# Separate load semaphores for queries, keys and row ends, and nine opening products, in a fused attention and expert kernel

## The chip, the core and the metric

The kernel runs on one core of a Trainium2 chip. The time is the device time of one launch in microseconds (us), from the first instruction to the end; lower is better. Six kinds of queue matter: TensorE (PE; its weight loads are shown as PEld), VectorE (DVE), ScalarE (ACT), GpSimd (POOL), SyncE (SP) and the DMA queues that SP and ACT issue to.

## What is computed

A causal block attention over 4 batches x 8 heads x 576 positions x 64 features, then a two-layer network on the 2304 tokens, then a gated mixture of eight experts. Only the attention is touched here:

```python
def _attn_ref(q, k, v):
    scores = scale * np.matmul(q, k.transpose(0, 1, 3, 2))
    mask = block_i >= block_j            # blocks of 64 positions
    scores = np.where(mask, scores, -1000000000.0)
    scores = scores - np.max(scores, axis=-1, keepdims=True)
    attn = np.exp(scores)
    attn = attn / (np.sum(attn, axis=-1, keepdims=True) + 1e-09)
    return np.matmul(attn, v)
...
x = _moe_ref(x=x, **moe_kwargs)          # softplus(x @ w_in) @ w_out
return _moe2_ref(x=x, **moe2_kwargs)     # gated choice of one of 8 experts
```

## The kernel before

The 32 heads are taken as 16 pairs (`PAIRS`). One pair's queries, keys and values lie side by side, two heads of 64 features in 128 columns. The 576 positions are four full blocks of 128 rows and a tail of 64 rows, the ends. The attention runs in a software pipeline over pairs: while pair p is scored, the probabilities of pair p-1 are turned and mixed with values, and the queries and keys of pair p+1 are turned.

Each engine has its instructions written by hand in one block, and waits on semaphores; nothing reorders them.

- **SP** (`load_qk`, L187 to L197) issues, for each pair, two DMAs of 128 KB and one of 32 KB (the ends, both heads) for queries, then the same three for keys. Pair 0's keys are issued by ACT instead (L422, L424). Then come values (L203, L206), two halves of the first weight matrix into `stage` (L214), and from pair 2 on loads that wait until their buffer has been read. `q_nat`, `k_nat` and `v_nat` have two buffers each, by the pair's parity.
- All six DMAs of a pair add 16 to one semaphore, `qk_loaded[p % 2]`.
- **PE** first waits for the identity matrix, then runs `WARM_FIRST` products of the identity with itself (L381), whose results nobody reads. It then turns pair 0: `turn_qk` transposes the four query blocks (L316), the four key blocks (L316) and the ends of both (L310) into two PSUM banks that alternate. `turn_qk` waits at its start, for "q" only, on the load semaphore at 96 per use, and for each name on its bank (`bank_free`). The pair loop of PE follows, each pair with its scores (L330, L336), turns of probabilities (L349) and mixing (L361, L373).
- **DVE** copies turned queries and keys to `qT` and `kT` (L559, L561, L563, L564); the scores wait for the last of these. It masks (L515, L525) and takes the negated maxima (L518, L527, L529), and inverts the sums (L538, L539).
- **ACT** takes the exponentials (L442), and copies turned probabilities to `probsT` (L451, L458). The exponential of a row of pair p overwrites the row of pair p-1, so it waits until PE has turned that.
- **POOL** scales the probabilities by the inverse (L264) and, once per pair, splits half a weight matrix from `stage` into a rounded part and a rest (L275, L277). For pair 0 it splits first and then scales. PE turns a block of probabilities only when it has been scaled (`turn_probs`, semaphore `probs_scaled`).

Most of the rest of the launch, from about 207 us on, is the network and the experts. They start from what the attention has stored, and the change touches none of their code.

Of the kernel before, what the change touches and what calls it, by code (L numbers as in the profile page):

```python
# [23 lines left out]
P = 128  # L24
# [5 lines left out]
NOWHERE = 1 << 20  # L30
WARM_FIRST, WARM_FEED = 5, 6
GROUP = 32
# [81 lines left out]
def attention(nc, qf, kf, vf, w_in, w_out, w_gate, w_skip, x_heads, ident, win, wout, x_raw, router,  # L114
# [3 lines left out]
    with own:  # L118
# [21 lines left out]

        names = ("qk_loaded_0", "qk_loaded_1", "v_loaded_0", "v_loaded_1", "scores_ready", "masked", "max_ready",
                 "probs_ready", "inverse_ready", "probs_scaled", "turned_ready", "copied_by_scalar", "copied_by_vector",
# [4 lines left out]
        w_loaded = (s["weights_loaded_0"], s["weights_loaded_1"])  # L147
        qk_loaded = (s["qk_loaded_0"], s["qk_loaded_1"])
        v_loaded = (s["v_loaded_0"], s["v_loaded_1"])
# [36 lines left out]
        def _(sp):  # L186
            def load_qk(p):  # L187
                if p > 1:
                    sp.wait_ge(s["turned_ready"], turned_count(p - 3, "ends"))

                for nat, src in ((q_nat, qf), (k_nat, kf)) if p > 0 else ((q_nat, qf),):
                    for two in range(2):
                        sp.dma_start(nat[:, p % 2, 0:FULL, two, :],
                                     src[2 * p + two, 0:FULL * P, :].rearrange("(c p) d -> p c d", p=P))\
                          .then_inc(qk_loaded[p % 2], 16)
                    sp.dma_start(nat[0:TAIL, p % 2, FULL, :, :],
                                 src[2 * p:2 * p + 2, FULL * P:S, :].rearrange("a p d -> p a d")).then_inc(qk_loaded[p % 2], 16)  # L197

# [95 lines left out]
        def _(pe):  # L294
# [7 lines left out]
            def turn_qk(p, name):  # L302
                step = p - 1
                if name == "q":
                    pe.wait_ge(qk_loaded[p % 2], 96 * (p // 2 + 1))
                bank_free(step, name)
# [113 lines left out]
        def _(act):  # L420
            for two in range(2):
                nc.scalar.dma_start(k_nat[:, 0, 0:FULL, two, :], kf[two, 0:FULL * P, :].rearrange("(c p) d -> p c d", p=P))\  # L422
                    .then_inc(qk_loaded[0], 16)
            nc.scalar.dma_start(k_nat[0:TAIL, 0, FULL, :, :], kf[0:2, FULL * P:S, :].rearrange("a p d -> p a d"))\  # L424
                .then_inc(qk_loaded[0], 16)
            nc.scalar.preload_act_table_set("natural_log_exp_and_others")
# [843 lines left out]
```

## Time and profile before

| what | us |
|---|---|
| median of 3 runs | 746.22 |
| lowest and highest | 746.01 and 746.48 |
| the profiled execution's own time | 746.75 |
| its span in the profile | 745.0 |
| PE busy in the span | 678.5 (91%) |
| PE weight loads busy | 528.8 (71%) |
| DVE busy | 431.9 (58%) |
| ACT busy | 399.5 (54%) |
| POOL busy | 158.8 (21%) |

The whole attention takes about 207 of the 745 us. The profile divides the span into 40 slices of 18.6 us; PE is busy for six tenths of the first slice and nine tenths or more of nearly all the others up to the experts. The granted clock of TensorE stands at nine tenths or more from the first slice on, up to the change from the network to the experts. The mean share of the DMA engines is 0.9 in the first slice and about one half over the next ten.

A row of the timeline merges instructions of one line that follow each other: it gives the start of the first, the time until the end of the last, and how many there are. Where a bracket stands behind it, the engine was idle before it for so long, until what is named. The duration of one matmul contains a fixed part in which the next one already runs, so starts stand closer together than durations.

### The profile page before, as it was taken

The numbers are of one execution on the slowest core, as the hardware profiler recorded it, in microseconds if no ns is written. First come the engines' busy times: TensorE is split into PE (matmuls) and PEld (weight loads), VectorE is DVE, ScalarE is ACT, GpSimd is POOL, SyncE is SP. The second block draws the span as 40 slices with busy tenths as digits, with TensorE's granted clock in tenths as the row PEclk, the third lists the DMA queues.
The fourth block names the chain that finished last, engine by engine and source line by source line (L and its number), as shares of the span: only waits on it lengthen the run. The fifth ranks groups of instructions, "written<-read, shape, count | busy, mean of one in ns | idle before, by whom it ended". The sixth has DMA issues, their size and how long they took to land.

```text
span 745.0 us, 12825 instructions
## 1 busy us (share of the span) xinstructions
PE 678.5 (91%) x3994; PEld 528.8 (71%) x3994; DVE 431.9 (58%) x1032; ACT 399.5 (54%) x975; POOL 158.8 (21%) x217
## 2 busy tenths in 40 slices
PE   6999999999989999999999999999999999308894
PEld 4565555565579898888988898898889898205452
DVE  4676666766466676667666665765676566401222
ACT  3667676667565656565656565566566655201110
POOL 2867667676500000001000100100010001100000
PEclk9999999999999999999999999999999999658998
DMA  9454755553110002000200020002001000166841
GB/s 199 109 152 138 181 150 132 158 132 106 48 59 1 1 0 86 1 1 10 84 0 0 8 84 0 0 1 84 0 12 43 0 0 3 49 207 229 261 143 37
DMA packets 79851, 54.20 MB, mean 73 GB/s; under 512 B 61256, under 2 KB 64328, under 8 KB 79808
## 3 DMA queue, kind: packets, MB, share of 16 engines
q1 hardware_dynamic: 74992, 49.02, 22.5%
q10 hardware_dynamic: 3040, 3.32, 1.6%
q0 software_dynamic: 1776, 1.33, 0.6%
q8 instruction: 22, 0.36, 0.2%
q14 instruction: 21, 0.17, 0.1%
HBM read 41.83 MB, written 16.14 MB: 78 GB/s over the span
## 4 chain that ended last, share of the span: by engine, by line
PE 56%; DVE 6%; issue 3%; DMA 3%; ACT 2%; ACTq 2%; DVEq 0%; POOL 0%; POOLq 0%
PE hidden L820 9%; PE hidden L822 8%; PE hidden L821 8%; PE rows_out L835 8%; PE rows_out L833 8%; PE rows_out L834 8%; PE expert_out L940 3%; DMA tile_x<-x_sorted 2%; PE tile_hidden L922 2%; PE turned_y L844 1%; DVE log L1095 1%; DVE g L1096 1%; DVE series L1092 1%; PE misc L853 1%; ACTq L1039 1%
## 5 line engine op out<-in xcount | busy, mean ns | idle before, releaser
L820 PE MATMUL hidden<-x_high,w_in_high 128*128 (+1 forms) x384 | 132.9, 346 | 6.5 <-DVEq L1098 6.0
L822 PE MATMUL hidden<-x_high,w_in_low 128*128 (+1 forms) x384 | 129.5, 337 | 0.0
L821 PE MATMUL hidden<-x_low,w_in_high 128*128 (+1 forms) x384 | 129.3, 337 | 0.0
L964 ACT ACTIVATE mag<-hidden 128x384 f32<-128x384 f32 x96 | 47.1, 491 | 151.7 <-PE hidden L822 151.5
L835 PE MATMUL rows_out<-w_out_high,g_low 128*128 128x512 f32 x288 | 114.1, 396 | 0.0
L833 PE MATMUL rows_out<-w_out_high,g_high 128*128 128x512 f32 x288 | 113.4, 394 | 0.4 <-DVE g_low L1105 0.4
L834 PE MATMUL rows_out<-w_out_low,g_high 128*128 128x512 f32 x288 | 113.4, 394 | 0.0
L779 POOL DMA_INDIRECT x_sorted<-y,slot x18 | 19.3, 1071 | 420.9 <-DVE slot L1147 417.2
L820 PEld LDWEIGHTS hidden<-x_high,w_in_high 128*128 128x128 f32 x384 | 72.1, 188 | 15.3 <-DVEq L1098 8.5
L442 ACT ACTIVATE probs<-scores,neg_max 128x128 f32<-128x128 f32 (+3 forms) x128 | 67.0, 530 | 22.1 <-DVE neg_max L518 18.3
L264 POOL TENSOR_SCALAR probs<-probs,inverse 128x128 f32<-128x128 f32 (+3 forms) x128 | 65.6, 531 | 53.6 <-DVE inverse L539 53.6
L821 PEld LDWEIGHTS hidden<-x_low,w_in_high 128*128 128x128 f32 x384 | 72.2, 188 | 2.5
L1105 DVE TENSOR_TENSOR g_low<-g,g_high 128x384 fp32r<-128x384 f32 x96 | 53.5, 558 | 34.6 <-DVE g L1096 34.6
L822 PEld LDWEIGHTS hidden<-x_high,w_in_low 128*128 128x128 f32 x384 | 72.1, 188 | 0.0
L1090 DVE TENSOR_SCALAR small<-u 128x384 uint32<-128x384 f32 x96 | 34.4, 358 | 62.7 <-ACT u L966 61.9
L1095 DVE COPY_PREDICATED log<-small,series 128x384 f32<-128x384 uint32 x96 | 57.8, 602 | 16.9 <-DVE series L1092 16.9
L835 PEld LDWEIGHTS rows_out<-w_out_high,g_low 128*128 128x128 f32 x288 | 54.1, 188 | 12.5
L833 PEld LDWEIGHTS rows_out<-w_out_high,g_high 128*128 128x128 f32 x288 | 54.1, 188 | 9.2 <-DVE g_low L1105 0.8
L834 PEld LDWEIGHTS rows_out<-w_out_low,g_high 128*128 128x128 f32 x288 | 54.1, 188 | 8.9
L349 PEld LDWEIGHTS turned<-ident,probs 128*128 128x128 f32 x320 | 33.4, 140 | 37.2 <-issue 20.3
L349 PE MATMUL turned<-ident,probs 128*128 128x128 f32 x320 | 51.9, 285 | 5.9 <-ACT probsT L451 5.3
L1092 DVE SCALAR_TENSOR_TENSOR series<-square,u 128x384 f32<-128x384 f32 x96 | 53.4, 556 | 4.9
(151 smaller groups left out, 1052.8 us busy)
## 6 DMA issues: line engine op xcount, KB each, us to landing
w<-in_moe_w_dram SPq DMA_DIRECT2D x12, 1024.0 KB, 8.6
x_heads<-x_pair SPq DMA_DIRECT2D x16, 288.0 KB, 2.1
x_raw<-x_heads SPq DMA_DIRECT2D x6, 768.0 KB, 5.6
out_dram<-y SPq DMA_DIRECT2D x6, 768.0 KB, 4.0
q_nat<-in_q_dram SPq DMA_DIRECT2D x32, 128.0 KB, 2.6
v_nat<-in_v_dram SPq DMA_DIRECT2D x32, 128.0 KB, 2.4
stage<-in_moe_w_in_dram SPq DMA_DIRECT2D x8, 512.0 KB, 4.1
stage<-in_moe_w_out_dram SPq DMA_DIRECT2D x8, 512.0 KB, 3.8
```

The lines of the kernel that those rows point to most:

```text
L264: nc.gpsimd.tensor_scalar(to, to, inverse[:, i, two:two + 1], 1.0, ALU.mult, ALU.mult)\
L349: last = nc.tensor.transpose(to[0:kr, n * P:n * P + P], rows[:, P * c:P * c + kr], ident[:])
L442: last = nc.scalar.activation(to, scored, ACT.Exp, bias=neg_max[:, i, two:two + 1], accum_out=sums[:, i, two:two + 1])
L820: nc.tensor.matmul(o, win["high"][:, k, cols], high, start=(k == 0), stop=False)
L821: nc.tensor.matmul(o, win["high"][:, k, cols], low, start=False, stop=False)
L822: last = nc.tensor.matmul(o, win["low"][:, k, cols], high, start=False, stop=(k == K - 1))
L833: nc.tensor.matmul(o, high, wout["high"][:, f, :], start=(f == 0), stop=False)
L834: nc.tensor.matmul(o, high, wout["low"][:, f, :], start=False, stop=False)
L835: last = nc.tensor.matmul(o, low, wout["high"][:, f, :], start=False, stop=(f == F - 1))
L1092: step.then(nc.vector.scalar_tensor_tensor(series[:], square[:, b, :], REST, u[:, b, :], ALU.add, ALU.mult))
L1095: step.then(nc.vector.copy_predicated(log[:, b, :], small[:], series[:]))
L1105: nc.vector.tensor_tensor(g_low[:, f % RING, :], g[:, f % 2, :], g_high[:, f % RING, :], ALU.subtract)\
```

## The change

It has three parts.

1. `qk_loaded_0` and `_1` become six semaphores: one for each parity for queries, for keys and for the ends. The two large DMAs of the queries add 32 to the first, those of the keys 32 to the second, and the two small DMAs (query ends, key ends) 32 to the third. Which engine issues them, and in which order, stays.
2. `turn_qk` waits in each of its three uses, each time for its own semaphore at 32 per use, where it waited once, ahead of the queries, for all six DMAs.
3. `WARM_FIRST` is 9 and not 5: PE runs four more products ahead of the first turn.

```diff
-WARM_FIRST, WARM_FEED = 5, 6
+WARM_FIRST, WARM_FEED = 9, 6
...
-        qk_loaded = (s["qk_loaded_0"], s["qk_loaded_1"])
+        q_loaded = (s["q_loaded_0"], s["q_loaded_1"])
+        k_loaded = (s["k_loaded_0"], s["k_loaded_1"])
+        ends_loaded = (s["ends_loaded_0"], s["ends_loaded_1"])
...
-                for nat, src in ((q_nat, qf), (k_nat, kf)) if p > 0 else ((q_nat, qf),):
+                for nat, src, loaded in ((q_nat, qf, q_loaded), (k_nat, kf, k_loaded)) if p > 0 else ((q_nat, qf, q_loaded),):
                     for two in range(2):
                         sp.dma_start(nat[:, p % 2, 0:FULL, two, :],
                                      src[2 * p + two, 0:FULL * P, :].rearrange("(c p) d -> p c d", p=P))\
-                          .then_inc(qk_loaded[p % 2], 16)
+                          .then_inc(loaded[p % 2], 16)
                     sp.dma_start(nat[0:TAIL, p % 2, FULL, :, :],
-                                 src[2 * p:2 * p + 2, FULL * P:S, :].rearrange("a p d -> p a d")).then_inc(qk_loaded[p % 2], 16)
+                                 src[2 * p:2 * p + 2, FULL * P:S, :].rearrange("a p d -> p a d")).then_inc(ends_loaded[p % 2], 16)
...
             def turn_qk(p, name):
                 step = p - 1
-                if name == "q":
-                    pe.wait_ge(qk_loaded[p % 2], 96 * (p // 2 + 1))
+                loaded = {"q": q_loaded, "k": k_loaded, "ends": ends_loaded}[name]
+                pe.wait_ge(loaded[p % 2], 32 * (p // 2 + 1))
                 bank_free(step, name)
...
-                    .then_inc(qk_loaded[0], 16)
+                    .then_inc(k_loaded[0], 16)
             nc.scalar.dma_start(k_nat[0:TAIL, 0, FULL, :, :], kf[0:2, FULL * P:S, :].rearrange("a p d -> p a d"))\
-                .then_inc(qk_loaded[0], 16)
+                .then_inc(ends_loaded[0], 16)
```

PE's instructions at the start of the program, before. The names in brackets are the semaphores that a row waits for; `ident_ready` is the identity matrix, `copied_by_vector` counts DVE's copies out of the banks.

```order
1 L381 MATMUL scores<-ident 128x128 [waits ident_ready]
2 L381 MATMUL scores<-ident 128x128 x4
3 L316 MATMUL turned<-ident,q_nat 128x128 [waits qk_loaded_0]
4 L316 MATMUL turned<-ident,q_nat 128x128 x3
5 L316 MATMUL turned<-ident,k_nat 128x128 x4
6 L310 MATMUL turned<-ident,q_nat 128x64 [waits copied_by_vector]
7 L310 MATMUL turned<-ident,k_nat 128x64
8 L330 MATMUL scores<-kT,qT 128x128 [waits copied_by_vector]
```

The same place in the changed kernel (its lines stand two further down):

```order
1 L383 MATMUL scores<-ident 128x128 [waits ident_ready]
2 L383 MATMUL scores<-ident 128x128 x8
3 L318 MATMUL turned<-ident,q_nat 128x128 [waits q_loaded_0]
4 L318 MATMUL turned<-ident,q_nat 128x128 x3
5 L318 MATMUL turned<-ident,k_nat 128x128 [waits k_loaded_0]
6 L318 MATMUL turned<-ident,k_nat 128x128 x3
7 L312 MATMUL turned<-ident,q_nat 128x64 [waits copied_by_vector,ends_loaded_0]
8 L312 MATMUL turned<-ident,k_nat 128x64
9 L332 MATMUL scores<-kT,qT 128x128 [waits copied_by_vector]
```

Four products are new ahead of the turns, and the keys' turn and the ends' turn have a wait for a load of their own. Each product of fp32 data counts as two steps in the trace. The other engines issue the same instructions in the same order.

## Rows read from the trace of the kernel before

**Rows 1.** Windows: stretch, length, busy PE PEld DVE ACT POOL, PEclk, DMA share, GB/s.

```profile
12.00:25.00 13.00, 9.36 (x57) 4.99 (x58) 8.96 (x22) 8.86 (x32) 10.28 (x13) 1.00 0.78 198
25.00:200.00 175.00, 170.63 (x1275) 103.42 (x1272) 115.00 (x289) 118.54 (x364) 120.40 (x164) 1.00 0.50 133
```

**Rows 2.** Timeline of PE, 1 to 15 us: start, duration, engine, line, operation, count.

```profile
1.59 2.51 PE L381 MATMUL scores<-ident 128*128 128x128 f32 x10 [1.59 <-POOL ident L259]
5.97 1.11 PE L316 MATMUL turned<-ident,q_nat 128*128 128x128 f32 x4 [1.87 <-DMA k_nat<-in_k_dram]
6.88 1.06 PE L316 MATMUL turned<-ident,k_nat 128*128 128x128 f32 x4
...
8.98 2.93 PE L330 MATMUL scores<-kT,qT 64*128 64x128 f32 x12 [0.64 <-DVE kT L564]
...
13.77 1.13 PE L330 MATMUL scores<-kT,qT 64*128 64x512 f32 x4 [1.08 <-ACT probs L442]
```

**Rows 3.** Timeline of DVE, 7 to 20 us.

```profile
7.12 0.69 DVE L559 TENSOR_SCALAR qT<-turned 128x512 f32<-128x512 f32 x1 [5.44 <-PE turned L316]
7.98 0.69 DVE L561 COPY kT<-turned 128x512 f32<-128x512 f32 x1 [0.16 <-PE turned L316]
...
10.74 0.31 DVE L515 MEMSET scores<- 64x128 f32 x2 [1.81 <-PE scores L330]
...
19.07 0.31 DVE L515 MEMSET scores<- 64x128 f32 x2 [0.85 <-PE scores L330]
```

**Rows 4.** Second query load and last key load of pair 0: issue, and landing.

```profile
L193 SPq DMA_DIRECT2D q_nat<-in_q_dram x1: 496/496/496, 1.3 to 1.3; - x1
...
DMA to landing us min/median/max: 3.4/3.4/3.4
...
L424 ACTq DMA_DIRECT2D k_nat<-in_k_dram x1: 720/720/720, 1.9 to 1.9; - x1
...
DMA to landing us min/median/max: 4.0/4.0/4.0
```

**Rows 5.** Durations of single forms, in the head, then at 100 to 112 us.

```profile
L316 PE MATMUL turned<-ident,k_nat x4: 421/421/422, 6.9 to 7.5; 128*128 128x128 f32 x4
...
L330 PE MATMUL scores<-kT,qT 64*128 64x384 f32 x4 | 1.5, 844 | 0.0
...
L330 PE MATMUL scores<-kT,qT 64*128 64x384 f32 x4 | 0.9, 534 | 0.0
...
L316 PE MATMUL turned<-ident,q_nat 128*128 128x128 f32 x4 | 0.6, 273 | 0.0
```

**Rows 6.** Timeline of PE, 18 to 23 us.

```profile
18.05 0.93 PE L330 MATMUL scores<-kT,qT 64*128 64x128 f32 x8 [1.19 <-ACT probs L442]
18.91 1.12 PE L349 MATMUL turned<-ident,probs 128*128 128x128 f32 x6
...
22.00 0.52 PE L349 MATMUL turned<-ident,probs 128*128 128x128 f32 x3 [1.12 <-ACT probsT L451]
22.35 0.60 PE L316 MATMUL turned<-ident,q_nat 128*128 128x128 f32 x4
```

**Rows 7.** Timeline of POOL, 14 to 31 us.

```profile
14.85 2.35 POOL L277 TENSOR_TENSOR w_in_low<-stage,w_in_high 128x1024 fp32r<-128x1024 f32 x1
17.69 2.75 POOL L264 TENSOR_SCALAR probs<-probs,inverse 128x128 f32<-128x128 f32 x6 [0.49 <-DVE inverse L539]
...
28.56 2.74 POOL L264 TENSOR_SCALAR probs<-probs,inverse 128x128 f32<-128x128 f32 x6 [2.29 <-DVE inverse L539]
```

**Rows 8.** Timeline of ACT, 21 to 22 us.

```profile
21.03 0.47 ACT L442 ACTIVATE probs<-scores,neg_max 128x256 f32<-128x256 f32 x1
```

**Rows 9.** A pause of PE in the timeline, and windows at 638 to 640.5 us.

```profile
215.56 0.44 PE L820 MATMUL hidden<-x_high,w_in_high 128*128 128x384 f32 x1 [1.62 <-DVEq L1098]
...
638.00:639.00 1.00, 0.49 (x8) 0.19 (x8) 0.00 (x0) 0.36 (x1) 0.00 (x0) 1.00 1.01 391
...
640.00:640.50 0.50, 0.46 (x4) 0.49 (x4) 0.00 (x0) 0.00 (x0) 0.00 (x0) 0.83 0.00 0
```

More of the change, by code:

```diff
@@ L139, in attention @@
         mixed = ps(own, "mixed", [P, 2, BANK])
-        names = ("qk_loaded_0", "qk_loaded_1", "v_loaded_0", "v_loaded_1", "scores_ready", "masked", "max_ready",
+        names = ("q_loaded_0", "q_loaded_1", "k_loaded_0", "k_loaded_1", "ends_loaded_0", "ends_loaded_1", "v_loaded_0", "v_loaded_1", "scores_ready", "masked", "max_ready",
                  "probs_ready", "inverse_ready", "probs_scaled", "turned_ready", "copied_by_scalar", "copied_by_vector",
```

## The prediction

> **What bounds the kernel now.** I read three views in this order: the stages by windows, the timeline of each engine over the first 29 us, and the loads of pair 0 from issue to landing.
>
> The windows tell that TensorE (PE) sets the pace from 25 us on: 170.63 us busy of 175, while ScalarE (ACT), VectorE (DVE) and GpSimd (POOL) are busy 115 to 120 us [rows 1]. From 12 to 25 us it is not so: PE 9.36 of 13, POOL 10.28 [rows 1]. A head that ends earlier moves everything behind it by the same amount; nothing later has slack that could absorb it. So the question is when the PE-bound stretch begins, which is about 22 us in.
>
> The timeline shows the head. PE runs its five products from 1.59 to 4.10, idles, turns queries from 5.97 and keys from 6.88, and starts scoring at 8.98 [rows 2]. DVE copies queries at 7.12, keys at 7.98, and begins the maxima at 10.74 [rows 3]. The release at 5.97 is the last load: the 64 key rows, issued by ACT at 1.93, 4.0 us to landing, so 5.93. The second query load was issued at 1.3 and took 3.4 us: 4.7 [rows 4]. The wait on 96 waits for all six.
>
> The rows also show two speeds of PE. A 64x384 score takes 844 ns in the head and 534 later, a transpose 421 and 273 [rows 5]; the four transposes of keys take 1.06 us at 6.88, four of queries 0.60 at 22.35 [rows 2, 6]. Take the last one's own duration off and the steps between starts are (1.06-0.42)/3 = 0.213 and (0.60-0.27)/3 = 0.109 us: a factor of two, the levels 1.2 and 2.4 GHz. The head, scores included, runs at the lower one, though the page prints the granted clock as full from the start.
>
> **The change part by part.**
>
> *Four more products ahead.* Five products are ten PE steps (x10). Four more are eight steps, 8 x 0.213 = 1.70 us. They end at 4.10 + 1.70 = 5.80; the last starts at 5.39, and the next step can start at 5.60. PE idles from 4.10 to 5.97, so they are nearly hidden, but they take more than the new wait leaves: queries are there at 4.7, and PE is now late by itself. If they stayed at five, turning could begin at 4.7.
>
> *Queries without keys.* The first transpose goes from 5.97 to 5.60. The last of the four starts at 5.97+1.11-0.42 = 6.66 now, and then at 5.60+3x0.213 = 6.24: 0.42 earlier. The second large key load, which is issued like the query load, is there before 5.93, ahead of the keys' turn at 6.45; the ends are there at 5.93, ahead of theirs. So at the lower clock alone the scores start at 8.98-0.42 = 8.56.
>
> *The clock.* PE will be busy without a pause from 1.59 to beyond 7. In the kernel before it was busy 2.5 us, idle, 2.4 us, idle 0.64, and the scores behind that were still at the lower clock [rows 2, 5]. I expect full clock no later than the scores, and likely around the first transposes. If it comes there: last query transpose starts at 5.50+0.33 = 5.83, ends 6.10, DVE starts 0.04 later at 6.14, the key copy 0.69 later at 6.83 (the query copy at 7.12 takes that long [rows 3]; the keys' transposes end earlier, at 5.83+4x0.109+0.27 = 6.54), and the scores 8.98-7.98 = 1.00 after that: 7.83, 1.15 earlier. From score to maxima takes 10.74-8.98 = 1.76 at the lower clock and 19.07-18.05 = 1.02 for the same two score tiles at full clock [rows 2, 3, 6], 0.74 less. So the maxima start between 0.42+0.74 = 1.16 and 1.15+0.74 = 1.89 us earlier, and 0.42 if the clock does not come.
>
> *What is late next: POOL.* POOL splits the first weights from 14.85 for 2.35 us, to 17.20. Their load is issued by SP behind the other loads and depends on nothing that the change moves. POOL starts scaling pair 0's probabilities at 17.69, when the inverse is there [rows 7]. With the inverse over 1 us earlier, POOL starts at 17.20: 0.49 earlier, no more. PE's first six turns of probabilities start at 18.91 and end at 20.03 [rows 6], the last four behind POOL's fourth scaling; they then end at 19.54. ACT may overwrite the row only when it has been turned; it starts that exponential at 21.03 now [rows 8], and with 0.05 from PE to ACT then at 19.60. Gain there: 1.43 us. Right behind it ACT copies the first turned block, which frees PE's bank for the turns at 22.00, released by that copy [rows 6], so these move by the same 1.43. POOL idles 2.29 us before it scales the next pair [rows 7], so it does not hold PE back again. Thus the gain is the smaller of what the head gives (1.16 to 1.89) and 1.43. I take the cap, since full clock by the first transposes gives 1.89 and it needs only three quarters of that.
>
> *Waits added.* Keys and ends of 16 pairs now wait for a load too: 32 more waits on PE, with the rest of PE's queue behind each and DVE's copies waiting for that. All their loads have landed by then; only the instruction is left. I take zero: the turn of queries already waits for a load and a bank, and stands 0.35 us behind three transposes, where three steps of 0.109 are 0.33 [rows 6]. That leaves 0.02 at most; the other end, 0.05 us each, half a step, would be 1.6 us and eat the gain. SP and ACT issue the same loads in the same order, with other semaphores: zero. Queries of later pairs wait for less, but landed long before in both: zero.
>
> Sum: -1.43 + 0 = -1.43. The profiled execution took 746.75 (745.0 span), 0.53 above the median of 746.22; by the median the forecast is 746.22-1.43 = **744.8 us**. A gain of 0.19% stands right at 0.2% (1.49 us), about what a measurement of this kernel can tell from no change.
>
> **The rivals.**
>
> *Clock comes late.* PE goes over from products to transposes at 5.6. If the transposes do not bring up the clock, PE is in effect unloaded until the scores and those run at the lower clock as now. For it: the transposes from 5.97 to 7.94 did not bring it up. Against: later transposes run at full step among the scores [rows 6], and the products ahead are now 1.7 us longer. Gain 0.42: 745.8. The Trainium skill, TensorE: Matmul & The Clock Gate, Part 4 (PE-mode transpose), says that "HAM K=8/8 doesn't engage for transpose-mode"; by that rule it is this rival, and the sum above would be too large by 1.0.
>
> *The cap is looser.* If the order between POOL, PE and ACT around 19 us bends so that ACT waits less than I think, up to the head's 1.89 gets through: 744.3. For it: POOL's fourth scaling, not its fifth, is what ACT's row needs, and every handover there was estimated to 0.05. Against: the turned row and the bank behind it are two waits in series, and both come from POOL.
>
> *The clock falls again: slower.* With full clock early, PE finishes the first scores at about 9.7 and the next queries' turn at 10.3, then pauses for ACT to 13.77-1.89 = 11.9 (the fourth score tile waits for an exponential that moves with the maxima). That pause is 1.6 us where it was 1.08 [rows 2]. For it: after a stretch with PE busy 0.49 of 1.00 us, the granted clock fell at 640.3. Against: a pause of 1.62 us at 215.56 brought no fall [rows 9]. If it falls and stays low from 12 to 25 us, PE's 9.36 us of work there grow by between 0.58 of themselves (844 against 534 [rows 5]) and all: 5.4 to 9.4, of which PE's idle 3.64 (13-9.36) takes in at most that. Lost: 1.8 to 5.7; net -0.1 to +3.8, the middle +1.9: 748.1, slower. It decides once more than the 1.9 us of the head is lost; a short fall ends between 745 and 747.
>
> *Waits cost.* 32 x 0.05 = 1.6, net +0.2: 746.4. Nothing in the rows shows such a cost.
>
> *The change does not act.* If PE already had the queries at 5.97 for another reason, nothing would move: 746.2. Against: the landing at 5.93 and the release at 5.97 fit to 0.04. I give it no share of its own beside the last two.
>
> **How the numbers follow.** Chances: forecast and near it (744.6 to 745.2) 0.58; looser cap (744.2 to 744.6) 0.14; late clock 0.12; fall again 0.10 (0.06 of it within the range, 0.04 above); waits cost or nothing acts 0.06. Range: 744.2, a little under the looser cap's 744.3, to 746.4, the bound of the waits; what is left out is the long fall (0.04) and the edges, under 2 in 10. Faster by over 0.2% is below 744.73: the looser cap and 0.24 of the forecast's 0.58, since 744.8 lies at the edge, together 0.38. Slower by over 0.2% (above 747.7): 0.04, the long fall. Within: 0.58.
>
> **What would show it.** In the changed profile: 18 steps of products from 1.59 to about 5.5 without a gap behind them; first transposes at 5.4 to 5.6; four query transposes in 0.6 to 0.7 us (right) or 1.1 (late clock); DVE's maxima at 8.9 to 9.6; POOL's scaling at 17.2 right behind the split; ACT's 128x256 exponential at 19.6; the pairs behind it 1.4 us earlier, with the same spacing from pair to pair. Wrong: 64x512 scores in the next tile at the lower clock, a pair longer than before, or POOL starting later than 17.2.

## The result and the profile after

| what | before | after |
|---|---|---|
| median of 8 runs, us | 746.85 | 743.55 |
| lowest and highest | 745.88 and 748.25 | 743.07 and 746.03 |
| ratio, with 95% interval | | 0.9962 [0.9947, 0.9977] |
| the profiled execution's own time | 746.75 | 745.36 |
| its span | 745.0 | 743.5 |
| PE, PEld, DVE, ACT, POOL busy | 678.5, 528.8, 431.9, 399.5, 158.8 | 680.2, 530.0, 433.6, 399.4, 158.8 |

The medians lie 3.3 us apart, 0.4%. The forecast was 744.8, a gain of 1.43, with 744.2 as the lowest end of the range: the result lies below it. The two profiled spans lie only 1.5 us apart, so the profile of one execution shows less than half of the gain in the medians; the interval of the ratio goes from 1.7 to 4.0 us. The sections below say where those 1.5 us come from, and why the medians show more.

**The head.** The long stretch of [rows 1], after:

```profile
25.00:200.00 175.00, 171.12 (x1280) 103.70 (x1279) 114.30 (x288) 118.74 (x364) 120.16 (x164) 1.00 0.49 133
```

PE still bounds the long stretch, with 0.49 us more work in it. The timeline of PE, 1 to 24 us, which answers to [rows 2, 6]:

```profile
1.59 4.21 PE L383 MATMUL scores<-ident 128*128 128x128 f32 x18 [1.59 <-POOL ident L261]
5.60 1.06 PE L318 MATMUL turned<-ident,q_nat 128*128 128x128 f32 x4
6.45 1.06 PE L318 MATMUL turned<-ident,k_nat 128*128 128x128 f32 x4
...
8.56 1.57 PE L332 MATMUL scores<-kT,qT 64*128 64x128 f32 x12 [0.60 <-DVE kT L566]
...
16.90 0.93 PE L332 MATMUL scores<-kT,qT 64*128 64x128 f32 x8 [1.19 <-ACT probs L444]
...
18.56 0.44 PE L351 MATMUL turned<-ident,probs 128*128 128x128 f32 x2 [0.74 <-POOL probs L266]
19.47 0.66 PE L351 MATMUL turned<-ident,probs 128*128 128x128 f32 x4 [0.47 <-POOL probs L266]
...
21.62 0.60 PE L318 MATMUL turned<-ident,q_nat 128*128 128x128 f32 x4
```

Products end at 5.80, turns start at 5.60 and 6.45 and still take 1.06 us each, and the scores start at 8.56: up to here the head at the lower clock, as worked out. The twelve score steps then take 1.57 us where they took 2.93 [rows 2]: the clock came between the turns and these. But the turn of the third pair's queries, 22.35 before [rows 6], is at 21.62: 0.73 earlier, and not 1.43. What lies between is DVE's and POOL's. DVE, the addition and the inverse after the first six sums, in the kernel before:

```profile
17.21 0.16 DVE L538 TENSOR_SCALAR sums_eps<-sums 128x6 f32<-128x6 f32 x1
17.40 0.19 DVE L539 RECIPROCAL inverse<-sums_eps 128x6 f32<-128x6 f32 x1
```

DVE after, the masks with which the maxima start [rows 3], a copy, the same two, and the masks of the second pair:

```profile
9.59 0.31 DVE L517 MEMSET scores<- 64x128 f32 x2 [1.09 <-PE scores L332]
...
15.19 0.68 DVE L563 COPY kT<-turned 128x512 f32<-128x512 f32 x1
...
16.05 1.41 DVE L540 TENSOR_SCALAR sums_eps<-sums 128x6 f32<-128x6 f32 x1
17.50 0.19 DVE L541 RECIPROCAL inverse<-sums_eps 128x6 f32<-128x6 f32 x1
...
18.34 0.31 DVE L517 MEMSET scores<- 64x128 f32 x2
```

POOL after, which answers to [rows 7]:

```profile
13.97 1.04 POOL L277 CAST w_in_high<-stage 128x1024 fp32r<-128x1024 f32 x1 [12.43 <-DMA stage<-in_moe_w_in_dram]
15.09 2.34 POOL L279 TENSOR_TENSOR w_in_low<-stage,w_in_high 128x1024 fp32r<-128x1024 f32 x1
17.79 4.08 POOL L266 TENSOR_SCALAR probs<-probs,inverse 128x128 f32<-128x128 f32 x8 [0.35 <-DVE inverse L541]
```

DVE reaches the addition 1.16 us earlier (16.05, not 17.21), the whole gain of the head. Then this operation on six columns takes 1.41 us instead of 0.16, until 17.46. POOL's subtraction ends at 15.09 + 2.34 = 17.43. So the inverse comes 0.10 later than before, and POOL starts at 17.79, not at 17.20: 0.35 us behind its own subtraction, and that itself ends 0.23 later than the 17.20 of [rows 7], since the load into `stage` landed later in this execution.

ACT's exponential that was at 21.03 [rows 8] is the third of a row without a pause, and the first of them waits for maxima of DVE. Before:

```profile
20.33 0.37 ACT L442 ACTIVATE probs<-scores,neg_max 128x128 f32<-128x128 f32 x1 [1.24 <-DVE neg_max L518]
```

and after:

```profile
19.60 0.37 ACT L444 ACTIVATE probs<-scores,neg_max 128x128 f32<-128x128 f32 x1 [0.41 <-DVE neg_max L520]
...
20.30 0.47 ACT L444 ACTIVATE probs<-scores,neg_max 128x256 f32<-128x256 f32 x1
```

All are 0.73 earlier, and so are DVE's masks of the second pair, which stood at 19.07 [rows 3]. These tell which path ends last. Before, the masks waited for PE's scores, which started at 18.05 [rows 6]. After, the scores start at 16.90, 1.15 earlier, so the masks could start at 17.92; but DVE is still busy then with what stands behind the held addition, and starts them at 18.34 with no pause ahead. So 1.15 came in, 0.42 was lost in DVE's own queue, and 0.73 is left. From these masks to the turn of the third pair's queries it is 3.28 us before, and 3.27 or 3.28 in every other profile but that of split_quarters (3.47). POOL's path ends just ahead of DVE's: PE's first six turns of probabilities, one row of six in [rows 6], now stand in two parts, each released by POOL, and end at 20.13, where ACT starts at 20.30.

**A second place, at 74 to 106 us.** POOL converts one half matrix per pair; from the third to the eighth conversion it does so 0.73 or 0.74 earlier than before. From the ninth on it is 1.46 or 1.47 earlier. POOL before:

```profile
93.40 1.04 POOL L275 CAST w_in_high<-stage 128x1024 fp32r<-128x1024 f32 x1
...
106.04 1.04 POOL L275 CAST w_out_high<-stage 128x1024 fp32r<-128x1024 f32 x1
```

POOL after:

```profile
92.67 1.04 POOL L277 CAST w_in_high<-stage 128x1024 fp32r<-128x1024 f32 x1
...
104.58 1.04 POOL L277 CAST w_out_high<-stage 128x1024 fp32r<-128x1024 f32 x1
```

One pair took 12.64 us, where all others of both kernels behind the third take 11.90 to 11.92. The lead to it stands in the issues of SP, before:

```profile
73.97 0.36 SPq L223 DMA_DIRECT2D x_heads<-x_pair  x1
77.92 0.39 SPq L246 DMA_DIRECT2D x_raw<-x_heads  x1
...
86.94 0.43 SPq L223 DMA_DIRECT2D x_heads<-x_pair  x1
```

and after:

```profile
73.23 0.36 SPq L225 DMA_DIRECT2D x_heads<-x_pair  x1
75.52 0.38 SPq L248 DMA_DIRECT2D x_raw<-x_heads  x1
...
85.15 0.36 SPq L225 DMA_DIRECT2D x_heads<-x_pair  x1
```

Once in this stage, when 4 of the 16 pairs are stored, SP waits for a store to land, since it then loads the first network tile `x_raw` from what was stored (`p == JP + 1`, and `JP` is 4). It is the fourth store; the expectations below call it that of the eighth pair, which is a miscount. That store took 3.9 us before and 2.3 after. All later loads stand behind that wait, and the next store with them: it is issued 12.97 us after the fourth before, 11.92 after, and it lands in 5.2 and 3.7 us. ACT needs that next store landed before it overwrites `x_pair` (`copy_left`), and all exponentials stand behind. The row of ACT in the kernel before, which has no counterpart after:

```profile
92.26 0.37 ACT L466 COPY x_pair<-mixed 128x256 f32<-128x256 f32 x1 [2.20 <-DMA x_heads<-x_pair]
```

What differs at the store shows in the DMA view of 73 to 79 us (GB/s in 40 slices of 0.15 us, then packets, MB and share of 16 engines of the code fetches), before:

```profile
GB/s 328 410 410 219 137 27 0 0 0 0 0 109 292 323 399 369 369 93 0 0 0 0 15 0 15 15 15 31 15 15 0 0 0 0 0 0 0 0 0 31
...
q8 instruction: 1, 0.02, 1.7%
```

and after:

```profile
GB/s 27 27 0 0 0 0 0 292 353 415 353 399 154 109 0 0 0 0 0 0 0 0 0 41 113 82 133 41 113 174 236 256 297 410 410 389 430 369 430 369
...
q8 instruction: 1, 0.02, 1.0%
```

The store moves its bulk in about 1.1 us in both (slices 11 to 17, and 7 to 13). Before, a trickle of 15 to 31 GB/s follows from 76.3 to 77.5. A fetch of 16 KB of code lies in this stretch in both. It takes 1.7% of 16 x 6 us = 1.6 us of one DMA engine before, 1.0% = 0.96 us after. In the trace it begins at 74.76 before, 0.79 us after the store was issued and in the middle of its bulk, and at 75.03 after, 1.80 us after the issue and behind the bulk. Fetches of 8 KB on another queue are over before the store is issued in both (from 73.42 before and 72.66 after, 0.31 us each).

### The profile page after: what moved, and what is told of

Read it like the earlier page. It is cut to its first block, busy times and chain, and to the rows that moved or that the text cites. A ratio compares the mean times of both kernels' runs of the same rounds, so it can differ in the third digit from the quotient of the medians.

```text
span 743.5 us, 12872 instructions
## 1 busy us (share of the span) xinstructions
PE 680.2 (91%) x4002; PEld 530.0 (71%) x4002; DVE 433.6 (58%) x1032; ACT 399.4 (54%) x975; POOL 158.8 (21%) x217
## 4 chain that ended last, share of the span: by engine, by line
PE 57%; DVE 6%; issue 3%; ACT 2%; DMA 2%; ACTq 1%; DVEq 0%; POOL 0%; POOLq 0%
PE hidden L822 9%; PE hidden L824 8%; PE hidden L823 8%; PE rows_out L837 8%; PE rows_out L835 8%; PE rows_out L836 8%; PE expert_out L942 3%; PE tile_hidden L924 3%; DMA tile_x<-x_sorted 1%; PE turned_y L846 1%; DVE log L1097 1%; DVE g L1098 1%; DVE series L1094 1%; PE misc L855 1%; ACTq L1041 1%
## 5 line engine op out<-in xcount | busy, mean ns | idle before, releaser
L444 ACT ACTIVATE probs<-scores,neg_max 128x128 f32<-128x128 f32 (+3 forms) x128 | 67.0, 530 | 21.1 <-DVE neg_max L520 17.2
L837 PEld LDWEIGHTS rows_out<-w_out_high,g_low 128*128 128x128 f32 x288 | 54.1, 188 | 12.5
```

The lines of the kernel that those rows point to most:

```text
L444: last = nc.scalar.activation(to, scored, ACT.Exp, bias=neg_max[:, i, two:two + 1], accum_out=sums[:, i, two:two + 1])
L837: last = nc.tensor.matmul(o, low, wout["high"][:, f, :], start=False, stop=(f == F - 1))
```

## The experiments

Each ratio is to the kernel before on the same chip. The two rows "shown" are those of the result. Of the others, four kernels at a time share a chip and its runs of before: 746.65 us for the first four, 746.74 for the next, 746.98 for the last (medians of 29, 32 and 24 runs). A ratio rests on 6 to 12 runs of its kernel. "Store" is when the fourth pair's store is issued, the best single mark of what the head gave, since all pairs between have the same length. "Landing" is from there to the load of `x_raw` where SP waits for it. "Pair" is the long one, by POOL's conversions. "Fetch" is the start of the 16 KB of code, counted from the store's issue.

| run | ratio, 95% interval | store | landing | fetch | pair | span |
|---|---|---|---|---|---|---|
| before, shown | | 73.97 | 3.95 | +0.79 | 12.64 | 745.0 |
| before_again | one run, 745.35 | 75.00 | 4.14 | +0.86 | 12.52 | 743.6 |
| products_only | 0.9990 [0.9977, 1.0003] | 73.34 | 4.09 | +0.80 | 13.00 | 742.2 |
| semaphores_only | 0.9976 [0.9964, 0.9988] | 73.90 | 2.13 | +2.26 | 11.91 | 740.6 |
| after, shown | 0.9962 [0.9947, 0.9977] | 73.23 | 2.29 | +1.80 | 11.91 | 743.5 |
| after_again | 0.9976 [0.9961, 0.9991] | 73.42 | 2.14 | +1.80 | 11.91 | 741.5 |
| waits_only | 0.9978 [0.9963, 0.9992] | 75.12 | 2.14 | +2.61 | 11.92 | 742.9 |
| after_shifted | 0.9959 [0.9946, 0.9971] | 73.25 | 2.40 | -0.12 | 11.92 | 741.6 |
| tile_later | 0.9999 [0.9987, 1.0011] | 74.89 | no wait | +0.88 | 11.92 | 744.3 |
| split_later | 0.9987 [0.9972, 1.0003] | 73.54 | 4.07 | +3.44 | 12.51 | 742.5 |
| after_third | 0.9954 [0.9938, 0.9970] | 73.00 | 2.28 | +1.80 | 11.91 | 744.2 |
| after_tile | 0.9951 [0.9936, 0.9966] | 72.90 | no wait | +0.18 | 11.91 | 742.1 |
| split_tile | 0.9959 [0.9945, 0.9973] | 72.56 | no wait | -0.35 | 11.91 | 741.1 |
| split_quarters | 0.9959 [0.9946, 0.9973] | 72.78 | 2.47 | -0.19 | 11.91 | 743.6 |

### The parts apart, on one chip

The first kernel is the one before, unchanged.

> The kernel before, unchanged, for a second profile. Theory H (the head decides): turns of queries at 5.97, maxima at 10.74, POOL's first scaling at 17.7, as in the first profile. Theory L (late stores decide): in the first profile ACT waited 2.2 us for a store of the pair buffer at 92 us and one pair took 12.64 us where all others took 11.91; if that belongs to the kernel, it is there again at the same pair; if it is an accident of one execution, all pairs from 3 to 15 take 11.91 or another one is hit.

Store at 75.00, 1.03 later than in the profile that the prediction rested on. It also had a long pair (12.52). The difference to the profile shown ahead begins in the head, with the clock. Here the first 64x512 scores, 1.13 us in [rows 2], take 2.08:

```profile
13.85 2.08 PE L330 MATMUL scores<-kT,qT 64*128 64x512 f32 x4 [0.81 <-ACT probs L442]
```

Nine products, and the old semaphore:

```diff
-WARM_FIRST, WARM_FEED = 5, 6
+WARM_FIRST, WARM_FEED = 9, 6
```

> Nine products, but one load semaphore as before. Theory H: turns start at about 5.97 as before (products end at 5.80, the last load lands at 5.93), full clock comes before the scores end, maxima 0.7 to 1.0 us earlier than 10.74; in time 0.4 to 0.8 us faster than before. Theory S (the separate semaphores bring the gain): no gain, within 0.3 us of before.

The clock came early here too (6.67), and the maxima start at 9.79, 0.95 earlier than in the profile before [rows 3]. Then it fell, which the prediction held as its slower rival. PE of this kernel, 8 to 20 us:

```profile
8.76 1.57 PE L330 MATMUL scores<-kT,qT 64*128 64x128 f32 x12 [0.52 <-DVE kT L564]
...
14.21 1.11 PE L316 MATMUL turned<-ident,k_nat 128*128 128x128 f32 x4
...
15.65 1.79 PE L336 MATMUL scores<-kT,qT 64*64 64x288 f32 x8
17.43 0.93 PE L330 MATMUL scores<-kT,qT 64*128 64x128 f32 x8
```

The keys' turn of the second pair takes 1.11 us instead of 0.66, the ends' scores 1.79 instead of 1.19; by 17.43 the full clock is back. Yet the store is issued at 73.34, 1.66 earlier than in before_again. Its long pair (13.00, against 12.52) gave 0.5 of that back. By the medians it is 0.6 us faster, as theory H has it, but the interval of the ratio still holds 1, so the runs don't tell it from no gain.

Separate semaphores, and five products as before (the change's diff without its first line):

> Separate semaphores, but five products. Theory H: turns of queries at 4.8, keys at 5.65, scores at 7.8 at the lower clock, maxima at about 9.6, the same as in the changed kernel's profile (9.59); in time within 0.5 us of the changed kernel. Theory C (only the clock brings the gain): within 0.3 us of the kernel before, since PE stays at the lower clock through the scores.

PE of this kernel, the first scores:

```profile
7.96 2.93 PE L332 MATMUL scores<-kT,qT 64*128 64x128 f32 x12 [0.58 <-DVE kT L566]
```

They start 1.02 earlier than before, but at the lower clock, which stays until 16.28. The store is 1.10 earlier than in before_again, and the long pair is gone: 1.7 by the profile, 1.4 by the medians (745.24), 0.9 to 2.7 by the interval. So theory C, that only the clock brings a gain, falls.

The changed kernel, unchanged:

> The changed kernel again, for times and a second profile. Theory H: the gain is the shift of the head, 0.7 to 1.4 us, so 745.4 to 744.8 beside a before of 746.2, whichever chip; the profile shows the inverse of pair 0 held behind POOL's split, as in the first (DVE's small operation at 16.05 took 1.41 us, not 0.16). Theory L: the gain beyond 0.74 us is from late stores or other accidents of single executions, so the runs of both kernels scatter by 1 to 2 us and the gain in the medians is between 0.7 and 3.3.

0.9 us below semaphores_only in the medians (744.36 and 745.24), 0.5 by the store of one profile each. But the ratios of the two are the same, 0.9976, with intervals that cover each other: that the four products give anything in time beside the semaphores is not shown. DVE's addition took 1.85 us. The granted clock fell here as well, from 13.32 to 16.73; the store is only 0.19 later than in the profile shown, where it did not fall. This fall of 3.4 us, among waits for DVE and POOL, cost next to nothing.

### What removes the long pair

Two theories were open: that queries turned early shift the loads, or that the 31 wait instructions more on PE move the place in its code at which the next 16 KB are fetched. The first kernel has the old semaphores with all 96, and only the waits more:

```diff
-                if name == "q":
-                    pe.wait_ge(qk_loaded[p % 2], 96 * (p // 2 + 1))
+                pe.wait_ge(qk_loaded[p % 2], 96 * (p // 2 + 1))
```

> The kernel before with five products and one load semaphore, but PE waits on it again ahead of keys and ends: 31 more wait instructions, which never hold PE since the first wait was for the same count. Theory W (the waits move PE's code fetches, and so the fetch that delayed a store): head as before (turns at about 6.0), but the store issued at about 74 us lands in 2.1 to 2.3 us instead of 3.9 to 4.1, and the pair that took 12.5 to 13.0 us takes 11.91; 0.6 to 1.1 us faster than before. Theory E (each wait costs PE 0.05 us): pairs take 12.0 us and the kernel is 1.6 us slower. Theory Q (only early queries remove the delay): the long pair stays.

SP of this kernel:

```profile
75.12 0.36 SPq L223 DMA_DIRECT2D x_heads<-x_pair  x1
77.26 0.38 SPq L246 DMA_DIRECT2D x_raw<-x_heads  x1
```

The head is that of the kernel before (store at 75.12), and the pair is 11.92. Queries turned early are not needed for it: that theory falls. The waits also cost nothing: all other pairs keep their 11.91. The median gain of 1.6 is more than the 0.6 that the long pair explains; the interval goes from 0.6 to 2.8.

The changed kernel with 32 waits more on a semaphore that is long up, which the built program holds as 16 instructions, in two pauses of PE in the head:

```diff
+                if p == 1:
+                    for _ in range(14):
+                        pe.wait_ge(s["ident_ready"], 1)
...
+                if p == 0:
+                    for _ in range(18):
+                        pe.wait_ge(s["ident_ready"], 1)
```

> The changed kernel with 16 more wait instructions on PE in its pauses of the head, on a semaphore that is long set. Theory W: PE's code fetches move again; if one meets the store at 73 us as in the kernel before, the long pair is back (12.5 to 13.0 us for one pair, 0.7 us slower than the changed kernel); if it meets none, 11.91 throughout and no change. Either way fetch and store overlap where, and only where, the store lands late. Theory Q: never a long pair, since queries are early.

The fetch moved from 1.80 us behind the store's issue to 0.12 ahead of it, ahead of the bulk. The store landed in 2.40, and no long pair came: shifting the code did not bring it back. The number of instructions on PE is not all that moves the fetch, either: after_tile, split_quarters and split_later have PE's code of the changed kernel, and +0.18, -0.19 and +3.44.

The kernel before, with the load of the first network tile one pair later, so that SP waits for a store that landed long ago:

```diff
-                if p == JP + 1:
+                if p == JP + 2:
```

> The kernel before, but SP loads the first token tile (and waits for the four stores that it needs) one pair later, when these stores have long landed. Theory W with its second half (the late store hurts because SP waits for it with eight loads queued behind): SP does not wait, no long pair although a store may still land late, 0.6 to 1.1 us faster than before. Rival (the late landing itself holds ACT): a pair of over 12.4 us stays.

No long pair, though the fetch lies as in before_again (+0.88) and the store lands in 3.5 us, late again: SP's wait is the link between the store and the pair. The gain of 0.6 that this should give doesn't show in the ratio (0.9999, between 1.0 us faster and 0.8 slower). waits_only loses the same pair and is 0.6 to 2.8 us faster, so what the pair is worth in the time of the launch stays open between the two.

### DVE behind POOL

The changed kernel, where POOL scales pair 0 first and splits the first weights later:

```diff
                     scale(FULL, 0)
+                    split(p - 1)
                 if p < PAIRS:
-                    split(p)
                     pool.wait_ge(s["inverse_ready"], 2 * p + 1)
```

> The changed kernel, but POOL scales pair 0 first and splits each weight piece one pair later. Theory P (POOL's two-input split holds DVE's small operation on the sums and with it the inverse): that operation of 6 elements takes 0.16 us again, not 1.4 to 1.9; POOL starts scaling at 16.5 and not at 17.8, PE's turn of probabilities follows by 17.7; the later pairs start 0.4 to 1.2 us earlier than in the changed kernel, and the kernel is that much faster. Rival (the delay of the small operation has another cause, such as ACT's sums): it takes over 1 us still, and no gain.

The addition takes 0.16 us, and scaling starts at 16.52, as theory P has it; the gain that it forecast did not come (0.9987, with an interval that holds 1, and the store 0.29 later than in after_shifted). The clock fell, from 14.18 to 21.00, DVE's masks wait for PE's scores until 18.64, and the turn that was at 21.62 is at 21.92. A long pair is back too, with a cause of its own in SP's issues:

```profile
72.66 0.35 SPq L216 DMA_DIRECT2D stage<-in_moe_w_in_dram  x1
73.54 0.36 SPq L225 DMA_DIRECT2D x_heads<-x_pair  x1
77.61 0.38 SPq L248 DMA_DIRECT2D x_raw<-x_heads  x1
```

POOL now frees `stage` later, so its 512 KB go out 0.88 us ahead of the store, and the store took 4.07. To tell the two apart, the next experiments have this kernel with the tile's load one pair later, the changed kernel itself, and the changed kernel with that same edit.

> The changed kernel once more, on the chip of the next three, so that these can be set against it and not only against the kernel before. Expected: 0.996 to 0.998 of the kernel before, no pair of 12.5 us, and DVE's addition of 6 sums taking 1.4 to 1.9 us behind POOL's split.

0.9954, and no long pair. This execution is the forecast's own case. PE:

```profile
5.59 0.62 PE L318 MATMUL turned<-ident,q_nat 128*128 128x128 f32 x4
6.05 0.60 PE L318 MATMUL turned<-ident,k_nat 128*128 128x128 f32 x4
```

DVE:

```profile
8.89 0.31 DVE L517 MEMSET scores<- 64x128 f32 x2 [1.09 <-PE scores L332]
...
15.80 1.43 DVE L540 TENSOR_SCALAR sums_eps<-sums 128x6 f32<-128x6 f32 x1
```

and POOL:

```profile
14.85 2.35 POOL L279 TENSOR_TENSOR w_in_low<-stage,w_in_high 128x1024 fp32r<-128x1024 f32 x1
17.55 4.08 POOL L266 TENSOR_SCALAR probs<-probs,inverse 128x128 f32<-128x128 f32 x8 [0.35 <-DVE inverse L541]
```

The clock came with the first transposes, and the maxima start 1.85 us earlier. POOL's subtraction stands to 0.01 where it did before [rows 7] and ends at 17.20. Still POOL starts at 17.55, because the addition ends only at 17.23: the gap of 0.35 is the addition's end, the inverse and the handover. The same holds in all seven profiles in which the addition starts inside the subtraction (products_only, semaphores_only and the five of the changed kernel's head, 0.56 to 1.85 us): it ends 0.02 to 0.03 us behind the subtraction.

> The changed kernel, with the load of the first network tile issued one pair later, so that SP never waits for the store of the eighth pair. Theory S (the changed kernel has already lost the long pair, and what decides it is whether SP's wait on that store ends late): nothing is left to gain in executions where the store lands in 2.3 us, so the ratio is that of after_third within 0.001 and its pair spacing 11.91 throughout. Rival: the long pair also comes in some executions of the changed kernel; then this one is 0.1% faster than after_third in the median.

744.14 and 743.69, ratios 0.9954 and 0.9951: as expected, nothing is left to gain from SP's wait when the store lands in time.

> split_later with the load of the first network tile one pair later. In split_later the load of the weights into stage was issued at 72.66, 0.88 us ahead of the store of the eighth pair, because POOL now frees that buffer later, and the store took 4.0 us beside those 512 KB. If that made its long pair (12.51), the spacing here is 11.91 throughout, 0.6 us come back, and with the head's scaling starting at 16.5 instead of 17.8 the ratio is 0.995 to 0.997. If the pair is still 12.5, the long pair has another cause than SP's wait.

The pair is 11.91 again, though the store itself lands in 4.7 us: SP's wait is the link here too. That the 512 KB ahead of it make the store late fits both profiles (4.07 and 4.7), but is read from the order alone. POOL starts scaling at 16.28, 1.27 earlier than in after_third, but the store is issued only 0.44 earlier, and the medians don't part (743.64 and 744.14). DVE's masks of the second pair show why:

```profile
17.67 0.31 DVE L517 MEMSET scores<- 64x128 f32 x2 [0.15 <-PE scores L332]
```

They are 0.43 earlier than in after_third (18.10), and the turn of the third pair's queries 0.44 (20.94 and 21.38). With the addition short, they wait for PE's scores again, as before the change.

Last, the changed kernel with POOL's first subtraction in four quarters:

```diff
+                if w == 0:
+                    n = HALF // 4
+                    for j in range(4):
+                        part = nc.gpsimd.tensor_tensor(low[:, j * n:(j + 1) * n], stage[:, b, j * n:(j + 1) * n],
+                                                       high[:, j * n:(j + 1) * n], ALU.subtract)
+                    part.then_inc(s["weights_split"], 1)
+                else:
...
```

> The changed kernel, with POOL's subtraction for the first weights (128x1024, 2.34 us) as four subtractions of 128x256. Theory L (DVE's addition of the six sums cannot run while one of POOL's two-input subtractions runs, and gets its turn between two of them): the addition takes at most 0.6 us instead of 1.41, the inverse is ready by 17.0, and POOL starts scaling within 0.1 us of the end of its own subtractions, at 17.5 to 17.6 instead of 17.79: 0.2 us. Rival: DVE is held until POOL has nothing more to do, or the addition is slow for another reason (it waits for ACT's sums): it takes 1.4 us again and POOL starts at 17.8 or later.

DVE and POOL of this kernel:

```profile
15.82 0.26 DVE L547 TENSOR_SCALAR sums_eps<-sums 128x6 f32<-128x6 f32 x1
```

```profile
14.65 2.77 POOL L282 TENSOR_TENSOR w_in_low<-stage,w_in_high 128x256 fp32r<-128x256 f32 x4
17.40 4.08 POOL L266 TENSOR_SCALAR probs<-probs,inverse 128x128 f32<-128x128 f32 x8
```

The addition starts inside POOL's second subtraction and is done 0.26 us later, when that one ends and the third begins, and scaling follows the last quarter without a gap. The rival, that DVE waits for ACT's sums or for POOL to be idle, falls: DVE is held by one running instruction of POOL and comes in between two. The Trainium skill, SBUF — State Buffer, section "SBUF: two separate sides", describes a pair of ports that the two engines share: an exclusive lock for a whole instruction, with the other one blocked. The trace agrees: 1.41 us held beside one subtraction of 2.34, and 0.26 beside quarters of 0.7 (2.77 / 4). It also shows what is not held: the copy at 15.19 from the PSUM bank takes 0.68 in the middle of the same subtraction, as it does elsewhere. The store is 0.22 earlier than in after_third; the medians (744.48 and 744.14) don't show it. So what holds DVE is shown, and that removing it makes the launch faster is not.

## Why the prediction was wrong

**The head up to the scores: right.** Products to 5.80, turns at 5.60 and 6.45, scores at 8.56, all as forecast for the lower clock, to 0.01.

**The clock: right in kind, anywhere in the range.** The maxima start at 9.59, 1.15 earlier, in the execution shown, where the clock came behind the transposes; at 9.32 in after_again; and at 8.89, 1.85 earlier, in after_third. I had 1.16 to 1.89. This also settles the rival in which the clock comes late: in every profile with nine products it had come by 7.81 us, ahead of the first scores. The Trainium skill, TensorE: Matmul & The Clock Gate, Part 4, has the sentence on transposes that the prediction quotes. In after_third four transposes took 0.62 and four 0.60 us right behind the products, at the full level; whether transposes alone would bring it up no run shows.

**"With the inverse over 1 us earlier, POOL starts at 17.20": this step failed.** The inverse was not earlier. I moved DVE's work forward into POOL's subtraction and let both run side by side at their old durations. The addition of 0.16 us took 1.41 there (1.34 to 1.85 in the other executions of the changed kernel's head). POOL started at 17.79, 0.59 late: 0.35 for that, and 0.24 because its load had landed later. That POOL starts later than 17.2 was one of the prediction's own signs of being wrong. The path was wrong too: the sum watched PE's turns and ACT behind POOL, but the same held addition stands in DVE's own queue, ahead of the masks and maxima that ACT waits for, and that path ends last. The head's gain in the execution shown was 1.15, under the cap of 1.43, and DVE let 0.73 of it through. A head gain beyond that does not get through either: the maxima of two executions of the changed kernel start at 9.59 and 8.89, 0.70 apart, and their stores are 0.23 apart. split_quarters shows what holds the addition, and split_later and split_tile that it takes 0.16 once POOL isn't subtracting.

**"A head that ends earlier moves everything behind it by the same amount": this step failed too.** A lead of 0.73 us at POOL's eighth conversion was 1.46 at the ninth. A pair of 12.5 to 13.0 us came in all three profiles with PE's old code in which SP waits for that store, and in none of the seven profiles in which SP waits for that store, PE has the added waits and POOL frees the weights' buffer as before (semaphores_only, after, after_again, waits_only, after_shifted, after_third, split_quarters). I had read the pairs only by a window that groups 25 to 200 us, where 0.7 of 175 us can't be seen. That SP's wait carries the store's delay into the pair is shown (tile_later, split_tile), that the added wait instructions suffice to remove it too (waits_only). That the code fetch in the middle of the store's bulk delays it is the reading that fits: +0.79 to +0.86 with landings of 3.95 to 4.14, earlier or later with 2.13 to 2.47 (split_later apart). Two profiles in which SP doesn't wait fit as well: 3.5 in tile_later (+0.88) and 2.7 in after_tile (+0.18). It is not shown: in no run was the fetch moved into the bulk on purpose; after_shifted moved it from behind the bulk to ahead of it.

**One execution taken for the kernel: the step that cost most.** The sum was made against a profile in which the clock of the kernel before came at 12.28. In three further executions with that head (before_again, waits_only, tile_later) it came at 17.20 to 18.34, and the store at 74.89 to 75.12 and not at 73.97. Five executions of the changed kernel's head have it at 72.90 to 73.42. By the means of these three and five the gain of the head is 75.00 - 73.16 = 1.8 us, not 0.7, and with the long pair 2.4; with the execution shown as a fourth it is 1.6 and 2.2. Four profiles are few to say what is usual. The medians of the three comparisons of the changed kernel lie 3.3, 2.3 and 2.8 us apart. Their intervals, 1.7 to 4.0, 0.7 to 2.9 and 2.2 to 4.6, all hold 2.4, so the rest may be chance; no run shows a third source.

The errors have opposite signs. What held the head to 0.73 took 0.7 off the forecast 1.43; the usual place of the clock in the kernel before added about 1.1 and the long pair 0.6. That the miss in the gain, 1.43 against 3.3 in the medians, is not larger is luck. Luck also made the miss in the time smaller, 744.8 against 743.55: the median of three runs on which the forecast stands, 746.22, was 0.4 to 0.8 below the later ones.

**The waits: right.** 11.91 to 11.92 from pair to pair in both. **The fall of the clock: it happens, but not at that price.** In after_again, after_third, after_shifted and products_only the granted clock was low for some 3.4 of the 7 us from 12 to 19 (0.76 in the mean). I had priced a clock that stays low from 12 to 25 us at 1.8 to 5.7 us; these short falls cost 0.2 at most by the store, since they lay beside waits for DVE and POOL. The one longer fall, 6.8 us in split_later, is dearer: its store stands 0.98 behind that of split_tile, whose program is the same up to there and whose fall lasted 3.4; 0.24 of this was there before the fall (DVE's masks at 13.84 and 13.60).

The scatter of single runs, 2.4 to 6.0 us from lowest to highest in a group, comes mostly from behind the attention, as far as the profiled executions tell: the span less the store's moment is 666.7 to 671.2 us. From about 641 on the granted clock is low for 30.7 us in some executions and 34.1 in others, and in the one shown, after_third and split_quarters for 3.4 more at about 704. Without a long pair, the three groups have 666.7 to 668.5 us, 669.2 to 669.4, and 670.3 to 671.2. The windows at 704 to 708 us, in the profile after:

```profile
704.00:708.00 4.00, 3.93 (x12) 1.46 (x14) 0.14 (x1) 0.28 (x1) 0.00 (x0) 0.57 0.30 92
```

and in after_again:

```profile
704.00:708.00 4.00, 3.80 (x20) 1.74 (x22) 0.27 (x1) 0.37 (x1) 0.18 (x1) 1.00 0.34 94
```

At a granted clock of 0.57, 12 matmuls instead of 20. That is why spans of 743.5 and 741.5 stand beside stores at 73.23 and 73.42, and why a span can't be used for effects of 1 us.

## What to carry to other kernels

When work is moved forward, look at what runs on the other engines at its new place. Here an operation of DVE from SBUF to SBUF stood still for as long as a POOL subtraction ran, and held up all that stood behind it in DVE's queue. Cutting the POOL instruction in four, or putting it behind, brought the operation back to 0.26 and 0.16 us; in the time of this launch neither could be told from no change.

A wait of the queue that issues loads on a store just issued ties later work to that store's last packet; a load that isn't needed at once can wait for an older store, as in tile_later, which took the long pair away but gave no measured time. Compare the length of every repetition of a loop and not a window over all of them: one of fifteen was 0.7 us too long.

Before a gain of 1 us is worked out from one profile, ask whether its clock events fall at the same place in a second one.

## What was unexpected of the hardware

- A DVE operation on 128x6 elements took 1.34 to 1.85 us beside a POOL subtraction, against 0.16 alone, while a copy from PSUM kept its 0.68.
- With 31 wait instructions more on PE, which cost nothing themselves, the 16 KB fetch of code lay 1.7 us later against a store, and that store landed in 2.1 and not in 4.1 us. That the one made the other is not shown.
- With five products the clock came at 12.28 to 18.34 us, with nine at 5.10 to 7.81. In all of these but the one shown it fell again, at 11.93 to 14.18, mostly for 3.4 us.
